# Router logits in unsplit fp32 on four column groups, and the first token tiles turned inside the flush of attention

## What was changed

The token tiles are no longer split into two parts: ScalarE copies the even tile of a pair, VectorE the odd one, both in fp32, into one of four buffers (those of the later weight ring). The logits of a pair are four fp32 matmuls, one for each 128 rows of the contraction, each with a stationary operand of 32 columns (8 used, the others zero) and output on its own 32 partitions, so that the four partial sums stand on four groups of partitions. ScalarE copies them to SBUF, and one fp32 matmul per token tile against a 0/1 matrix `sel` adds the four and turns the result to token-major form in PSUM, where VectorE reads it. The first two tiles are transposed ahead of the last unit's transposes in attention's flush, and the last unit's transposes go ahead of the values of the unit before. GpSimd fills `wgs` and `sel` in the first head.

```diff
--- before.py
+++ after.py
@@ -181,12 +181,12 @@
 
         with ExitStack() as st:
             sb = pool_of(st)
-            gxh, gxl = ([x[:].rearrange("p f c -> p (f c)")[:, i * 2 * DM:(i + 1) * 2 * DM].rearrange("p (k t m) -> p k t m", k=KD, t=2)
-                         for i in range(2)] for x in (hth, htl))
+            gx = [r[:].rearrange("p (k t m) -> p k t m", k=KD, t=2) for r in ring]
             wg = sb("wg", [P, KD, E1])
-            wgs = sb("wgs", [P, KD, 2 * E1], F32R)
+            wgs = sb("wgs", [P, KD, P // KD])
+            sel = sb("sel", [P, E1])
             hot = wl[:].rearrange("p i w -> p (i w)")[:, 4 * PW:4 * PW + NT * P].rearrange("p (t m) -> p t m", t=NT)
-            lgt = sb("lgt", [2 * E1, NT, P])
+            lgt = sb("lgt", [P, NT // 2, 2 * P])
             col = sb("col", [P, NT, NXE])
             row = sb("row", [P, P])
             tok = sb("tok", [P, NT])
@@ -244,6 +244,9 @@
                 return near(j)[:, OFF:OFF + SEQ]
             return fr[:, OFF:OFF + SEQ] if j % 2 == 0 else fr[:, 1024 - P:1024 - P + SEQ]
 
+        x_bank = [back[0][:, 0, :], front[:, 0, :]]
+        lg_bank = [TURN, back[1][:, 0, :]]
+
         def sides(j):
 
             return (0, SEQ) if j % 2 == 0 else (SEQ, 0)
@@ -311,7 +314,8 @@
         s_pr, s_pp = sem("s_pr"), sem("s_pp")
 
         s_wg, s_bc = sem("s_wg"), sem("s_bc")
-        s_xt, s_xte, s_xtl = sem("s_xt"), sem("s_xte"), sem("s_xtl")
+        s_xt, s_xe, s_xo = sem("s_xt"), sem("s_xe"), sem("s_xo")
+        s_sel = sem("s_sel")
         s_lgt, s_lgc, s_lg = sem("s_lgt"), sem("s_lgc"), sem("s_lg")
         s_r = sem("s_r")
         s_ge = sem("s_ge")
@@ -524,9 +528,14 @@
             wait(pool, s_mode, 2)
             head(0, True)
             wait(pool, s_wg, 16)
+            pool.memset(wgs[:], 0.0).then_inc(s_bc, 1)
+            wait(pool, s_bc, 18)
             pool.tensor_copy(wgs[:, :, 0:E1], wg[:]).then_inc(s_bc, 1)
-            wait(pool, s_bc, 18)
-            pool.tensor_tensor(wgs[:, :, E1:2 * E1], wg[:], wgs[:, :, 0:E1].bitcast(F32), ALU.subtract).then_inc(s_bc, 1)
+            pool.memset(sel[:], 0.0).then_inc(s_sel, 1)
+            for i in range(KD):
+                wait(pool, s_sel, i + 1)
+                pool.affine_select(out=sel[:], in_=sel[:], compare_op=ALU.not_equal, fill=1.0, base=-i * (P // KD),
+                                   pattern=[[-1, E1]], channel_multiplier=1).then_inc(s_sel, 1)
             with pool.Fori(1, HEADS) as h:
                 head(h, False)
             for part in range(3):
@@ -719,48 +728,60 @@
                     step(h, j, False)
             for j in range(US):
                 step(HEADS - 1, j, False, True)
+            pe.wait_ge(s_bc, 19)
+            pe.wait_ge(s_sel, KD + 1)
+            LG = S[0][:, 0, 0:NT * E1].rearrange("p (t e) -> p t e", e=E1)
+
+            def turn_tile(t):
+
+                pe.wait_ge(s_norm, 3 * (2 * HEADS - 2 + t // QT) + t % QT // 3 + 1)
+                if t == 1:
+                    pe.wait_ge(s_ea, US * HEADS - 1)
+                elif t > 1:
+                    pe.wait_ge(s_xo if t % 2 else s_xe, t // 2)
+                for i in range(KD):
+                    last = pe.transpose(x_bank[t % 2][:, i * P:(i + 1) * P], x_nat[:, t, i * P:(i + 1) * P], ident[:])
+                last.then_inc(s_xt, 1)
+
+            def logits_t(q):
+
+                pe.wait_ge(s_xe, q + 1)
+                pe.wait_ge(s_xo, q + 1)
+                if q >= 2:
+                    pe.wait_ge(s_lgc, q - 1)
+                for i in range(KD):
+                    g = slice(i * (P // KD), (i + 1) * (P // KD))
+                    last = pe.matmul(lg_bank[q % 2][g, 0:2 * P], wgs[:, i, :], gx[q % NR][:, i, :, :], start=True, stop=True)
+                last.then_inc(s_lgt, 1)
+
+            def gather_logits(q):
+
+                pe.wait_ge(s_lgc, q + 1)
+                for t in range(2):
+                    last = pe.matmul(LG[:, 2 * q + t, :], lgt[:, q, t * P:(t + 1) * P], sel[:], start=True, stop=True)
+                last.then_inc(s_lg, 1)
+
+            turn_tile(0)
+            turn_tile(1)
+            pe.wait_ge(s_prob, UT * HEADS)
+            turn_first(US - 1, far_main(US + 1))
+            turn_rest(US - 1, near(US + 1))
             pe.wait_ge(s_eb, 8 * HEADS)
             pe.wait_ge(s_blk, US * HEADS - 1)
             values(US - 2, fr).then_inc(s_val, 1)
-            pe.wait_ge(s_prob, UT * HEADS)
-            turn_first(US - 1, far_main(US + 1))
-            turn_rest(US - 1, near(US + 1))
             pe.wait_ge(s_ea, US * HEADS)
             pe.wait_ge(s_blk, US * HEADS)
             pe.wait_ge(s_ov, US * HEADS - 2)
             values(US - 1, near(US)).then_inc(s_val, 1)
-
-
-            pe.wait_ge(s_ov, US * HEADS)
-            pe.wait_ge(s_bc, 19)
-            LG = S[2][:, 0, 0:NT * 2 * E1].rearrange("p (t e) -> p t e", e=2 * E1)
-
-            def logits_t(q):
-
-                pe.wait_ge(s_xtl, 2 * q + 2)
-                if q >= 2:
-                    pe.wait_ge(s_lgc, q - 1)
-                for i in range(KD):
-                    for x in (gxh, gxl):
-                        last = pe.matmul(S[0][0:2 * E1, q % 2, 0:2 * P], wgs[:, i, :], x[q % 2][:, i, :, :],
-                                         start=i == 0 and x is gxh, stop=i == KD - 1 and x is gxl)
-                last.then_inc(s_lgt, 1)
-
-            for t in range(NT):
-                pe.wait_ge(s_norm, 3 * (2 * HEADS - 1) if t < QT else 3 * (2 * HEADS - 1) + (t - QT) // 3 + 1)
-                if t >= 2:
-                    pe.wait_ge(s_xtl, t - 1)
-                for i in range(KD):
-                    last = pe.transpose(banks[t % 2][:, i * P:(i + 1) * P], x_nat[:, t, i * P:(i + 1) * P], ident[:])
-                last.then_inc(s_xt, 1)
-                if t % 2 == 1 and t > 1:
-                    logits_t(t // 2 - 1)
+            for q in range(1, NT // 2):
+                turn_tile(2 * q)
+                turn_tile(2 * q + 1)
+                logits_t(q - 1)
+                if q > 1:
+                    gather_logits(q - 2)
             logits_t(NT // 2 - 1)
-            for t in range(NT):
-                if t % 2 == 0:
-                    pe.wait_ge(s_lgc, t // 2 + 1)
-                last = pe.transpose(LG[:, t, :], lgt[:, t, :], ident[0:2 * E1, 0:2 * E1])
-            last.then_inc(s_lg, 1)
+            gather_logits(NT // 2 - 2)
+            gather_logits(NT // 2 - 1)
             pe.wait_ge(s_oh, 1)
             pe.wait_ge(s_bc, 19)
             oh2 = rt[0][:].rearrange("p t e -> p (t e)")
@@ -783,7 +804,6 @@
                     pe.wait_ge(s_xs[1], 16 * (m + tiles_of(m, 1)))
                 if isinstance(m, int) and m == 0 and b == 0:
                     pe.wait_ge(s_te, 1)
-                    pe.wait_ge(s_xtl, NT)
                 else:
                     pe.wait_ge(s_xl, 2 * m + b)
                 for t in range(tiles_of(m, b)):
@@ -956,9 +976,23 @@
                     step(h, j, False)
             for j in range(US):
                 step(HEADS - 1, j, False, True)
+            def take_tile(t):
+
+                q = t // 2
+                act.wait_ge(s_xt, t + 1)
+                if q >= NR:
+                    act.wait_ge(s_lgt, q - NR + 1)
+                act.copy(gx[q % NR][:, :, 0, :], x_bank[0].rearrange("p (k m) -> p k m", k=KD)).then_inc(s_xe, 1)
+
+            def take_logits(q):
+
+                act.wait_ge(s_lgt, q + 1)
+                act.copy(lgt[:, q, :], lg_bank[q % 2][:, 0:2 * P]).then_inc(s_lgc, 1)
+
             act.wait_ge(s_val, US * HEADS - 2)
             pair_blocks(US - 2, near(US))
             outputs(HEADS - 1, US - 3, near(US))
+            take_tile(0)
             act.wait_ge(s_ta, US * HEADS)
             evacuate(US - 1, 0, far_main(US + 1)).then_inc(s_ea, 1)
             act.wait_ge(s_tc, US * HEADS)
@@ -967,13 +1001,10 @@
             outputs(HEADS - 1, US - 2, fr)
             act.wait_ge(s_val, US * HEADS)
             outputs(HEADS - 1, US - 1, near(US))
-
-
-            for t in range(NT):
-                act.wait_ge(s_xt, t + 1)
-                if t % 2 == 0 and t >= 4:
-                    act.wait_ge(s_lgt, t // 2 - 1)
-                act.copy(gxh[t // 2 % 2][:, :, t % 2, :], banks[t % 2].rearrange("p (k m) -> p k m", k=KD)).then_inc(s_xte, 1)
+            for q in range(1, NT // 2):
+                take_tile(2 * q)
+                take_logits(q - 1)
+            take_logits(NT // 2 - 1)
             act.wait_ge(s_ge, 1)
             act.activation(rt[2][:], rt[1][:], ACT.Exp).then_inc(s_ge, 1)
 
@@ -1150,7 +1181,19 @@
                     step(h, j, False)
             for j in range(US):
                 step(HEADS - 1, j, False, True)
+
+            def take_tile(t):
+
+                q = t // 2
+                dve.wait_ge(s_xt, t + 1)
+                if q >= NR:
+                    dve.wait_ge(s_lgt, q - NR + 1)
```

(35 more changed lines are left out.)

## The program it belongs to

```python
def _attn_ref(q, k, v, tau):
    scores = scale * np.matmul(q, k.transpose(0, 1, 3, 2))
    thresh = np.max(scores, axis=-1, keepdims=True) - tau
    scores = np.where(scores >= thresh, scores, -1000000000.0)
    ...
    return np.matmul(attn, v).astype(np.float32)

def _moe_ref(x, w_gate, w1, w2):
    logits = x @ w_gate
    expert_idx = np.argmax(logits, axis=1)
    logits_shift = logits - logits.max(-1, keepdims=True)
    probs = np.exp(logits_shift)
    probs /= probs.sum(-1, keepdims=True) + 1e-09
    gate_w = probs[np.arange(N), expert_idx]
    for e in range(E):
        mask = expert_idx == e
        ...
        h = np.maximum(xe @ w1[e], 0.0)
        ye = h @ w2[e]
        out[mask] = gate_w[mask, None] * ye
    return out.astype(np.float32)
```

## The kernel as it stood

| | before |
|---|---|
| time, median of 3 runs | 1471.78 us (1471.73 to 1472.77) |
| profiled execution, its own time / its span | 1473.29 us / 1471.5 us |
| busy: PE, PEld, DVE, ACT, POOL | 97%, 85%, 50%, 39%, 10% |
| 306 to 309 us (end of attention's flush) | PE 1.91, DVE 0.39, ACT 1.14 us busy |
| 309 to 329 us (router loop) | PE 18.41, PEld 13.48, DVE 14.20, ACT 10.47 us busy |
| granted TensorE clock, 309 to 329 / 329 to 331 / 331 to 360 us | 1.00 / 0.93 / 0.50 |
| first load of expert weights issued | 351.28 us |
| first matmul of the experts | 366.21 us |

### One profiled run, no edit

How to read it: one execution, slowest core, us unless ns; L and a number is a source line. 1 busy time by engine, 2 the same in 40 slices (tenths; PEclk the granted TensorE clock), 3 DMA queues, 4 the chain that set the end, 5 groups by cost and what they waited for, 6 DMA issues and landing times.

```text
span 1471.5 us, 27431 instructions
## 1 busy us (share of the span) xinstructions
PE 1423.0 (97%) x10398; PEld 1251.1 (85%) x10398; DVE 737.3 (50%) x1174; ACT 572.2 (39%) x1016; POOL 152.7 (10%) x302
## 2 busy tenths in 40 slices
PE   7999999982999999999999999999999999999999
PEld 5777777762888888899999999999999999999998
DVE  5888888867677777764222243222332222422222
ACT  5777777752566666653112232111221111311111
POOL 2222222211111122201000000000000000000000
PEclk9999999995999999999999999999999999999999
DMA  4322222104688888875000021000120000100001
GB/s 84 69 67 66 66 66 66 35 17 136 212 281 276 276 284 301 297 257 173 0 1 1 0 72 43 1 0 1 43 73 1 1 0 1 59 22 22 22 22 43
DMA packets 156075, 127.26 MB, mean 86 GB/s; under 512 B 88768, under 2 KB 129824, under 8 KB 156000
## 3 DMA queue, kind: packets, MB, share of 16 engines
q1 hardware_dynamic: 148304, 103.94, 23.5%
q0 software_dynamic: 6640, 21.97, 4.2%
q10 hardware_dynamic: 1056, 0.26, 0.1%
HBM read 110.02 MB, written 16.12 MB: 86 GB/s over the span
## 4 chain that ended last, share of the span: by engine, by line
PE 88%; DVE 5%; DMA 2%; issue 2%; ACT 2%; SPq 1%; DVEq 0%; ACTq 0%
PE front L826 8%; PE front L828 8%; PE front L827 8%; PE front L813 6%; PE front L815 6%; PE front L814 6%; PE back L813 6%; PE back L612 6%; PE back L815 6%; PE back L814 6%; PE front L637 4%; PE back L827 3%; PE back L828 3%; PE back L826 3%; PE front L648 2%; DMA ring<-in_moe_w 2%
## 5 line engine op out<-in xcount | busy, mean ns | idle before, releaser
L993 ACT ACTIVATE hth<-front 128x384 fp32r<-128x384 f32 (+1 forms) x132 | 61.1, 463 | 509.6 <-PE front L815 507.7
L826 PE MATMUL front<-wh,hth 128*128 128x512 f32 x584 | 229.4, 393 | 1.6 <-DVE htl L1326 1.6
L828 PE MATMUL front<-wh,htl 128*128 128x512 f32 x584 | 227.7, 390 | 0.0
L827 PE MATMUL front<-wl,hth 128*128 128x512 f32 x584 | 227.6, 390 | 0.0
L1298 DVE TENSOR_TENSOR wl<-ring,wh 128x1024 fp32r<-128x1024 f32 x160 | 191.2, 1222 | 52.2 <-ACT wh L984 49.5
L984 ACT CAST wh<-ring 128x1024 fp32r<-128x1024 f32 x160 | 163.0, 1052 | 68.2 <-DMA ring<-in_moe_w 68.0
L813 PE MATMUL front<-xch,wh 128*128 128x384 f32 (+1 forms) x528 | 170.5, 323 | 4.5 <-DVE xcl L1306 4.5
L815 PE MATMUL front<-xch,wl 128*128 128x384 f32 (+1 forms) x528 | 170.4, 323 | 0.0
L814 PE MATMUL front<-xcl,wh 128*128 128x384 f32 (+1 forms) x528 | 170.2, 322 | 0.0
L813 PE MATMUL back<-xch,wh 128*128 128x384 f32 (+1 forms) x528 | 169.2, 320 | 0.6 <-DVE htl L1312 0.6
L815 PE MATMUL back<-xch,wl 128*128 128x384 f32 (+1 forms) x528 | 169.0, 320 | 0.0
(11 more groups left out here) (221 smaller groups left out, 2511.2 us busy)
## 6 DMA issues: line engine op xcount, KB each, us to landing
ring<-in_moe_w SPq DMA_DIRECT2D x160, 512.0 KB, 3.8
tokens_x<-x_nat SPq DMA_DIRECT2D x16, 288.0 KB, 4.4
x_nat<-compact_y POOLq DMA_DIRECT2D x6, 768.0 KB, 6.9
raw<-in_q SPq DMA_DIRECT2D x32, 128.0 KB, 2.4
vv<-in_v SPq DMA_DIRECT2D x32, 128.0 KB, 2.2
raw<-in_k SPq DMA_DIRECT2D x30, 128.0 KB, 2.6
vv<-in_v SPq DMA_DIRECT2D x64, 16.0 KB, 2.0
out<-x_nat SPq DMA_DIRECT2D x3, 256.0 KB, 2.1
```

What stands on the lines that cost most here:

```text
L826: pe.matmul(acc_bank[t], hth[:, f, ts], w2_block(wh, f), start=f == 0, stop=False)
L827: pe.matmul(acc_bank[t], hth[:, f, ts], w2_block(wl, f), start=False, stop=False)
L828: last = pe.matmul(acc_bank[t], htl[:, f, ts], w2_block(wh, f), start=False, stop=f == KF - 1)
L993: act.activation(hth[:, f, 0:n], hb(f, n), ACT.Relu).then_inc(s_hh, 1)
```

## Expected

TensorE was taken to bound the changed stretch, with routing and experts in series behind it. 2.8 + 3.8 - 1.9 + 2.0 = 6.7 us won, less 0.4 us, gave 1465.4 us, range 1463.2 to 1469.5.

## On the chip

Change in run time: -0.44%.

| | before | after |
|---|---|---|
| time, median | 1472.19 us (1471.73 to 1473.02) | 1465.97 us (1465.1 to 1466.52) |
| ratio, 95% interval | | 0.9956 (0.9944 to 0.9969) |
| span of the profiled execution | 1471.5 us | 1464.3 us |
| last looped values (40 matmuls) start | 302.10 us | 301.85 us |
| second pair's turn starts | 310.62 us | 306.64 us |

The kernel became faster by 6.2 us in these runs (0.44%, 0.31 to 0.56%). Of the 7.2 us between the two spans 6.7 are there at the first reduction, and 0.25 of those stand before the changed stretch begins. They are not the change's: in the trace of the second set the changed kernel starts its last looped values at 302.11 us, where the kernel before does.

The account below looks back on a forecast made before the run.

Parts of the forecast that it names:

- TensorE sets the end there: Router loop: the chain of waits runs on TensorE alone, 2.12 us a pair; time won before VectorE's first reduction moves the end.
- The gap ahead of the second pair: Between attention's last values and the second pair's turn: turning the first pair early lets it start near 307.8, winning 2.8 us.
- The logits at 0.48 instead of 0.96 us a pair: Router loop: four column groups overlap, two rounds of 0.24 us each, winning 3.8 us over eight pairs.
- the forecast's strongest way to slower: Router logits: the four groups don't overlap, 1.9 us a pair, 13 us worse, kernel 1478 us; slower overall had chance 0.04.
- The gathering at 0.27 us a pair: Router loop: two added unsplit matmuls, four passes at 68 ns, in seven pairs, costing 1.9 us back.
- The loop on TensorE alone, 1.9 us won over eight pairs: Router loop: 3.8 us won by overlapping logits matmuls, less 1.9 us given back to two added matmuls a pair.
- The tail: From the router loop's end to the first reduction: 3.7 us becomes about 1.7 us, winning 2.0 us.
- The 0.4 us taken off for GpSimd's extra work and the early copy: First head and attention's flush: extra GpSimd work and the first tile's copy ahead of a block copy cost 0.4 us.

Follow-up runs that it names:

- the second set: Later runs of the unchanged and changed kernels beside two kernels with gathering by transposes, one also with pairs in twos: changed 1465.76 us against 1472.78 us.

## Looking back

### Why the prediction was right

The forecast was 1465.4 us, between 1463.2 and 1469.5; 1465.97 us was measured. The main cause of the gain is that TensorE no longer waits in attention's flush and for the first pair of tiles: the stretch from the last looped values to the second pair's turn takes 4.79 us instead of 8.52, 3.7 of the 6.5 us won up to the first reduction of the logits. The new order in the flush does this by itself: with it alone and the logits still split, the kernel took 1468.9 against 1472.5 us, and that distance shrank by 3.7 us. The other part of the change, unsplit logits on four column groups and the shorter tail, is nearly as large: with it alone the kernel took 1469.4 us, and the distance shrank by 3.5 us. The two overlap by 0.65 us, since both remove the wait for the first pair's low part; on top of each other the new order is worth 3.0 and the new logits 2.8 us.

- **TensorE sets the end there.** Right: in the changed kernel the chain of waits runs on TensorE alone from 306.1 to 324.4 us, and the 6.7 us won at the first reduction arrive at the end of the span as 7.2. The routing on VectorE moves as a block. Of the rest, 0.56 us is the load of the first expert's weights, which took 8.94 us in one trace and 9.50 in the other. It took between 8.3 and 9.7 us in the eleven traces, 8.94 and 8.85 in two of the changed kernel, so nothing shows that this part is the change's doing.
- **The gap ahead of the second pair, forecast 2.8 us.** Measured 3.73 us (8.52 to 4.79 from the last looped values to the second pair's turn). Mis-sized because the last values were left almost where they had been, at 307.3 with an end near 307.8: they started at 305.95. Turning two tiles while ScalarE copies blocks fills one wait, and putting the last unit's transposes ahead of the values removes the next. On the changed logits the tiles alone were worth 1.9 us and the swap alone 1.2 us.
- **The logits at 0.48 instead of 0.96 us a pair.** Right: two rounds. All four groups start within 0.02 us and the second round follows 0.24 us later. The chain of waits gives 0.57 us, because it holds one of the two changes between 128-column and 32-column work, about 0.1 us each. But the split matmuls had such gaps too (0.20 and 0.22 us around them where 0.12 is the pace), so the saving came as forecast: from the odd tile's turn to the end of the logits 1.56 us became 1.10. On one group the logits took 1.84 us a pair and the kernel 1476.9 us, slower than the 1472.5 us before; on two groups 0.99 us and 1469.8 us. So the overlap of the groups decides the sign of this change, as the forecast's strongest way to slower said (it gave 1478 us without overlap and 1469.7 us with overlap in pairs).
- **The gathering at 0.27 us a pair.** Half of what it cost: 0.54 us in the chain, 0.47 from its start to the next turn. The price was taken from the small transposes of the logits, 68 ns each. But a transpose goes through the array once and an unsplit fp32 matmul twice, and each pass loads 128 stationary columns, 0.11 us from load to load, although only 8 columns stream. With one transpose per tile instead and the sum on VectorE, a pair took 1.81 instead of 2.04 us and the kernel 1464.3 us, beside 1465.8 for the changed kernel measured beside it.
- **The loop on TensorE alone, 1.9 us won over eight pairs.** Measured 1.0 us: eight pairs of 2.12 us, 16.96 us, became 15.95 us from the second pair's turn to the last pair's logits. TensorE wasn't quite alone: in the kernel before, the turn of an odd tile began 0.12 us after the low part of the odd tile before it was done, as the first lines below show, and the two turns of a pair stood 0.60 us apart where they now stand 0.47. That wait of about 0.1 us a pair, which the forecast left out, is gone and hides part of the miss on the gathering.
- **The tail, forecast 2.0 us.** Measured 1.7 us (3.58 to 1.86, from the end of those eight pairs to the reduction). Some 0.5 us of it was a wait for the last tile's low part, shown by the last line below. Behind the last pair's logits two gatherings stand back to back, 1.12 us in the chain, where the forecast had counted one.

```profile
314.02 1.29 DVE L1179 TENSOR_TENSOR htl<-front,hth 128x512 fp32r<-128x512 f32 x2 [0.52 <-ACT hth L976]
314.83 0.42 PEld L754 LDWEIGHTS front<-ident,x_nat 128*128 128x128 f32 x4 [0.21 <-issue]
315.43 0.42 PEld L754 LDWEIGHTS front<-ident,x_nat 128*128 128x128 f32 x4 [0.18 <-issue]
...
328.11 0.29 PE L745 MATMUL front<-hth,wgs 128*16 128x256 f32 x1 [0.47 <-DVE htl L1179]
```

So the sum was right by cancellation, and that is luck: 3.73 + 1.01 + 1.72 = 6.46 us where 2.8 + 1.9 + 2.0 = 6.7 was forecast, with the gap 0.9 us too small, the loop 0.9 us too large and the tail 0.3 us too large. The 0.4 us taken off for GpSimd's extra work and the early copy didn't show: in two traces of the changed kernel the last looped values started at 301.85 and 302.11 us, not later than the 302.10 of the kernel before, and from there to the reduction no engine but TensorE stands in the chain.

### What to carry to other kernels

Price a small matmul by its passes and by the stationary columns each pass loads, not by what streams, and take the price from a row of the same kind: a transpose is not an unsplit matmul. Matmuls on separate column groups do run at once, so that a thin stationary operand in fp32 needs no split; but each change between narrow and full-width work costs 0.1 us or a little more, so group them (four turns, two pairs' logits, two gatherings in a row gave 0.14 us a pair). Where a pipeline is flushed, look at each wait of the engine that sets the end and put work of the next stage into it: here a new order alone was worth 3.7 us, as much as the halved logits and the shorter tail alone (3.5 us).

### What the runs showed of the hardware

The granted clock of TensorE decided 0.57 us of the routing in a way that no kernel was meant to. The clock is full (2.4 GHz) up to 330.7 us before, 326.1 us in the changed kernel, and 330.3 us in the one with the flush undone; then it is at half (1.2 GHz) until the experts run. The two prefix matmuls of the routing started at 333.10, 326.39 and 329.69 us, so of these three the last alone ran at the full clock. Its timeline:

```profile
329.69 0.51 PE L789 MATMUL front<-rt,lower 128*128 128x144 f32 x2 [2.05 <-DVE rt L1224]
330.04 0.41 PE L790 MATMUL front<-rt,ones 128*128 128x144 f32 x2
```

and that of the changed kernel:

```profile
326.39 0.85 PE L788 MATMUL front<-rt,lower 128*128 128x144 f32 x2 [2.06 <-DVE rt L1223]
327.03 0.69 PE L789 MATMUL front<-rt,ones 128*128 128x144 f32 x2
```

From the first reduction to the expert table the kernel with the flush undone took 18.37 us, the changed one 18.95. The eleven traces fall into two sets by this alone: 18.4 to 18.5 us in the four whose prefix matmuls ran at the full clock (flush undone, one group, two groups, gathering by transposes) and 18.9 to 19.0 in the other seven.

At the other end no such order shows. The clock came back 5.46 us after the experts' first matmul before, 4.74 us in the changed kernel and 2.94 us with two column groups; from that matmul to the end the three took 1105.3, 1105.4 and 1104.0 us. But the kernel with the flush undone took 1105.1 us although its clock came back only after 6.1 us, so where the 1.4 us come from stays open. What this teaches is that a distance within the changed stretch tells such kernels apart when medians don't.

Four matmuls on four column groups started 0.006 to 0.007 us apart. The Trainium skill ("TensorE: Matmul & The Clock Gate", Part 3: Packing small matmuls) has about 4 ns between the starts of tiles that overlap. The trace has a little more, and agrees that they overlap.
